# Where loads stand in a queue between table loads, and where two units stand in an MLP's last period

### What does this kernel compute?

```python
h_filt = (np.maximum(pos_emb @ w1, 0.0) @ w2) * np.exp(-0.01 * pos)[:, None]
u = x * v                                             # 12480 x 128
Uf = np.fft.rfft(u, n=2 * S, axis=1)
Hf = np.fft.rfft(h_filt, n=2 * S, axis=0)
y = x * np.fft.irfft(Uf * Hf[None], n=2 * S, axis=1)[:, :S, :]
h = y @ w_in;   y2 = np.maximum(h, 0.0) ** 2 @ w_out         # 128 -> 2048 -> 128
h = y2 @ w_in2; out = h / (1.0 + np.exp(-1.702 * h)) @ w_out2   # 128 -> 2048 -> 128
```

### Which lines change?

The first piece's x and v stand in the queue behind table pieces 5 and 6 - x behind the load of table piece 5 (`k == 5`), v behind that of table piece 6 - and no longer ahead of all of them. Pieces 5 and 6 stand behind the last table load. GpSimd begins with piece 0 of half 1 in group 5, where it was group 3. In the last full period UP2's units 6 and 7 stand at places 15 and 16, where they were at 16 and 17, and the empty place is the last.

```diff
-U_FIRST = 3
+U_FIRST = 5
+FIRST_U_AT = 5, 6
...
-        def load_u(h, i):
+        def load_u(h, i, both=(0, 1)):
             c = h * HC + i * PC
-            for to, rows in zip(x_and_v(h, i), (x_ch, v_ch)):
-                sp.dma_start(to, rows[:, c:c + PC, :]).then_inc(ld_u[i], 16)
+            for n in both:
+                sp.dma_start(x_and_v(h, i)[n], (x_ch, v_ch)[n][:, c:c + PC, :]).then_inc(ld_u[i], 16)
...
         stage_done(sp, "s1", 0)
-        load_u(1, 0)
         for k in range(RING, NG):
-            if k == NG - RING:
-                sp.wait_ge(u_folded, PIECES + 3 + 1)
-                load_u(1, 5)
             load_f(0, k)
-        sp.wait_ge(u_folded, PIECES + 4 + 1)
-        load_u(1, 6)
+            if k in FIRST_U_AT:
+                load_u(1, 0, (FIRST_U_AT.index(k),))
+        for i, consumed in ((5, 3), (6, 4)):
+            sp.wait_ge(u_folded, PIECES + consumed + 1)
+            load_u(1, i)
...
     U = len(ORDER)
+    IN_AT = ORDER.index((IN, 0))
+    AT_LAST = {IN_AT: (UP2, 6), IN_AT + 1: (UP2, 7), IN_AT + 2: (IN, 0)}
...
             return SECOND[p]
+        if real == NT - 1 and p >= IN_AT:
+            return AT_LAST[p]
```

### Where does the old version spend its time?

How to read it: one execution, slowest core, us unless ns; L and a number is a source line. 1 busy time by engine, 2 the same in 40 slices (tenths; PEclk the granted TensorE clock), 3 DMA queues, 4 the chain that set the end, 5 groups by cost and what they waited for, 6 DMA issues and landing times.

```text
span 1409.5 us, 22600 instructions
## 1 busy us (share of the span) xinstructions
PE 1397.7 (99%) x8342; PEld 1385.3 (98%) x8342; DVE 852.0 (60%) x1100; ACT 1000.8 (71%) x1428; POOL 189.0 (13%) x157
## 2 busy tenths in 40 slices
PE   9998999999999999999999999999999999999999
PEld 9998999999999999999999999999999999999998
DVE  6744636746666666666666666666666666666664
ACT  7654345556777777777777777777777777777776
POOL 5577405540000000000000000000000000000000
PEclk9999999999999999999999999999999999999999
DMA  8544333560000000000000000000000000000000
GB/s 267 140 113 109 106 100 106 162 187 21 19 19 19 18 13 12 12 18 18 18 18 18 18 18 18 18 18 18 18 18 18 18 18 18 18 18 18 6 7 13
DMA packets 32645, 63.74 MB, mean 45 GB/s; under 512 B 3964, under 2 KB 24876, under 8 KB 32348
## 3 DMA queue, kind: packets, MB, share of 16 engines
q1 hardware_dynamic: 32064, 62.76, 15.2%
q10 hardware_dynamic: 540, 0.42, 0.1%
HBM read 50.38 MB, written 6.39 MB: 40 GB/s over the span
## 4 chain that ended last, share of the span: by engine, by line
PE 96%; DMA 1%; ACT 1%; POOL 1%; DVE 0%; issue 0%; SPq 0%; ACTq 0%
PE ps L1204 26%; PE ps L1206 26%; PE ps L1205 25%; PE ps L884 5%; PE ps L449 4%; PE ps L900 4%; PE ps L947 3%; PE ps L953 3%; PE ps L925 1%; DMA f_ring<-in_fwd 1%; ACT big L646 1%; POOL big L400 0%; DMA big<-in_pos_by_pair 0%; PE ps L872 0%; POOL big L594 0%
## 5 line engine op out<-in xcount | busy, mean ns | idle before, releaser
L1192 DVE TENSOR_TENSOR act_lo<-act_f,act_hi 128x832 fp32r<-128x832 f32 x480 | 487.0, 1025 | 120.9 <-ACT act_hi L1148 112.6
L1204 PE MATMUL ps<-act_hi,w_hi 128*128 128x416 f32 x960 | 338.4, 353 | 0.7 <-DVE act_lo L1192 0.7
L1204 PE MATMUL ps<-in_hi,w_hi 128*128 128x416 f32 x960 | 336.6, 351 | 0.0
L1205 PE MATMUL ps<-act_lo,w_hi 128*128 128x416 f32 x960 | 336.2, 350 | 0.0
L1206 PE MATMUL ps<-act_hi,w_lo 128*128 128x416 f32 x960 | 336.0, 350 | 0.0
L1206 PE MATMUL ps<-in_hi,w_lo 128*128 128x416 f32 x960 | 335.6, 350 | 0.0
L1205 PE MATMUL ps<-in_lo,w_hi 128*128 128x416 f32 x960 | 335.0, 349 | 0.0
L1190 DVE CAST act_hi<-act_f 128x832 fp32r<-128x832 f32 x240 | 143.3, 597 | 291.9 <-ACT act_f L1143 291.9
L1138 ACT ACTIVATE relu<-ps 128x832 f32<-128x832 f32 x240 | 207.8, 866 | 130.7 <-PE ps L1206 126.6
L1145 ACT ACTIVATE act_f<-ps 128x832 f32<-128x832 f32 x240 | 207.2, 863 | 102.0 <-PE ps L1206 101.9
L1143 ACT ACTIVATE act_f<-relu 128x832 f32<-128x832 f32 x240 | 216.1, 900 | 22.1 <-ACT relu L1138 0.4
(11 more groups left out here) (74 smaller groups left out, 1097.9 us busy)
## 6 DMA issues: line engine op xcount, KB each, us to landing
f_ring<-in_fwd SPq DMA_DIRECT2D x52, 240.0 KB, 2.6
big<-in_inv SPq DMA_DIRECT2D x27, 338.0 KB
big<-in_x_by_channel SPq DMA_DIRECT2D x16, 390.0 KB
big<-in_v_by_channel SPq DMA_DIRECT2D x16, 390.0 KB
x_tile<-in_x_by_tile SPq DMA_DIRECT2D x30, 208.0 KB, 2.7
xy_tile<-big SPq DMA_DIRECT2D x60, 104.0 KB, 2.5
out<-yT SPq DMA_DIRECT2D x30, 208.0 KB, 1.9
big<-in_pos_by_pair SPq DMA_DIRECT2D x15, 208.0 KB, 5.1
```

The costliest lines, as they stand in the source:

```text
L1192: nc.vector.tensor_tensor(lo[:, :, :], f[:, :, :], hi[:, :, :].bitcast(F32), ALU.subtract)\
L1204: nc.tensor.matmul(to, w_hi[w][:, cols], hi, start=first, stop=False)
L1205: nc.tensor.matmul(to, w_hi[w][:, cols], lo, start=False, stop=False)
```

### How long did it take before?

| what | us |
|---|---|
| time, median of 3 | 1415.91 |
| two lowest of the 3 | 1415.41, 1415.91 |
| profiled execution, its own time | 1411.62 |
| profiled execution, span | 1409.5 |
| PE busy | 1397.7 (99%) |
| ACT busy | 1000.8 (71%) |
| DVE busy | 852.0 (60%) |
| POOL busy | 189.0 (13%) |
| table piece, issue to landing, median | 2.6 |

### What was predicted before the run?

TensorE was taken to bound the kernel nearly everywhere; 1.7 + 3.5 + 1.9 + 0.5 - 0.35 = 7.3 us took 1415.9 to 1408.6 us, between 1405.5 and 1412.5 us, with 0.98 for within 2%.

### What happened to the run time?

The kernel now needs 0.71% less time.

The changed kernel takes 1403.75 us (median of 4, 1403.59 to 1404.21), the kernel before 1415.41, 1415.91 and 1419.07 us beside it. The ratio is 0.9929 with a 95% interval of 0.9907 to 0.9951: 7 to 13 us, about 10 us, are gained, where 7.3 were forecast. The 2842.29 us of before is one execution that no other one resembles, and the ratio leaves it out. The profiled execution of the changed kernel took 1403.59 us, its span is 1401.5 us, 8.0 us under the span shown of before.

The account below looks back on a forecast made before the run.

Parts of the forecast that it names:

- The second wait: Step 2 of half 0: TensorE waits 3.5 us for a table piece issued only after the fold of piece 3; should vanish.
- 1.9 us of clock: Step 2 of half 0: granted clock at 0.50 slows two groups of eight matmuls; 1.9 us, going with the 3.5 us wait.
- The first wait: Step 2 of half 0: TensorE waits 1.7 us for a table piece behind 780 KB of x and v; should vanish.
- The sum of 7.3 us: Whole kernel: 1.7 + 3.5 + 1.9 + 0.5 - 0.35 = 7.3 us gained, from 1415.9 to 1408.6 us.
- The end of the last period: End of last full period: TensorE's 0.50 us wait for the second MLP's unit 7 goes, with units one place sooner.
- GpSimd's lateness: Last sum before step 3 of half 0: GpSimd some 0.35 us late, so 0.35 us of the gain come back.
- The rival: Step 2 of half 0: x and v only move the first wait to pieces 6 and 7; with its other half, 1417 us.
- Its other half: GpSimd's work, two groups later, delays step 3 and following table loads by as much as was gained; ends at 1417 us.

### Why the forecast gain was right in kind and too small in one term

**The main cause.** TensorE bounds the kernel, and in step 2 of half 0 it stood still twice for a table piece that was late in SyncE's queue. Putting the loads of x and v behind the tables took both waits away, and with them the slow clock behind them: step 2 lasts 70.8 us after, 77.8 and 82.7 us in two executions of before, and 84.3 us in one of before with only the last period changed. The mean granted clock says the same of the executions without a trace: 1.000 in every one of the changed kernel, 0.996 or less in 39 of 77 of the kernel before. The new order in the queue alone took the kernel from 1415.35 to 1404.76 us. The kernel before and the changed one differ by 10.6 us in medians of runs side by side.

**The second wait, forecast at 3.5 us and 1.9 us of clock: right.** With only pieces 5 and 6 moved behind the tables, the second wait, for table piece 22, was gone; the kernel that kept this wait alone was 5.55 us slower than the one with neither. It comes from a condition in the queue, the fold of piece 3: with this wait kept and GpSimd's folds two groups later, the wait grew from 3.83 to 9.14 us, and the kernel 6.2 us more. So the later start of GpSimd would have cost time had the loads not been moved behind the tables.

**The first wait, forecast at 1.7 us: the term that was too small.** The mechanism was right, x and v of piece 0 standing ahead of the table piece; with only these moved the wait was gone. The size was read from one execution that was among the fastest: 1411.62 us where the table of times had 1415.41 and 1415.91. In two executions with the same queue the wait was 4.15 and 4.77 us, and then the clock fell behind it too, 2.8 and 1.8 us more, which the execution read did not show at all. Taking this wait alone away gave 5.0 us in the median, and leaving it alone in place cost 3.5 us, not 1.7. Why its length differs is seen in part: of the 3.1 us between the execution of 1411.62 us and that of 1418.42 us, 0.6 are a later issue of pieces 1 to 4 (3.1 MB, still ahead in the queue) and 2.5 a longer time from there to the landing. Until 2 us before the table piece landed the rates were 209 and 205 GB/s, near each other; in the last 2 us the DMA engines were busy for 0.87 of the time in the one and 0.36 in the other. That fits a few of the 16 engines finishing late, which no run tested, and why they would is open. That the loads in front set the landing is shown: with x and v ahead the table piece landed after 6.9 to 10.0 us, with x alone after 5.5, with neither after 2.6 to 4.5.

The Trainium skill, "DMA: Bandwidth & Descriptors", section "Queues, rings and completion order", says that the descriptors of one issuing engine's queue are consumed in ring order on each DMA engine. The traces agree: that 240 KB table piece took 6.9 to 10.0 us to land with x and v of piece 0 ahead of it and 2.6 to 4.5 us without, the lower of which is what table pieces take in the median.

**From which number the gain is taken.** The sum of 7.3 us was of one execution, and was taken off the median, 1415.9. Off that execution's own time, 1411.62 us, it gives 1404.3 us; measured were 1403.75 us. Between the two profiled executions step 2 is 7.0 us shorter, where its terms in the sum give 6.75. So the sum was right for the execution it was read from; a gain of a fast execution was set against a median that holds longer waits, and the forecast time came out 4.9 us too long. The waits removed were not a fixed cost but nearly all of the time that varied: before spread from 1409.9 to 1420.3 us over its runs, the one of 2842.29 us left out, after from 1403.5 to 1404.7 us.

**The clock, told as the rows have it.** Behind idle times of TensorE of 2.60, 3.53, 3.76, 3.83, 4.15, 4.77 and 9.14 us the granted clock was at its lower level, 1.2 GHz, over parts of the next two to four groups of eight matmuls, 1.8 to 3.1 us lost each time; behind 1.69 us it stayed at 2.4 GHz. Length alone does not give the loss: 2.8 us behind an idle time of 4.15 us, 1.8 behind one of 4.77. Some 0.3 us of each are no matter of the clock, as 0.29 us idle at the full clock cost 0.56. With useless matmuls in the same two waits it did not fall, though the table piece landed as late as before, and 1.5 us came back in step 2 each time, 1.5 and 1.0 us in the medians. The Trainium skill, "TensorE: Matmul & The Clock Gate", section "What's actually happening", calls throttling the state that activity releases, with 1.2 and 2.4 GHz as its two levels; the runs with filled waits agree.

**The end of the last period, forecast at 0.5 us: right.** TensorE's wait for the second MLP's unit 7 is gone, and from step 3 of half 0 to the end the profiled executions with the new places last 1265.7 to 1265.8 us, those with the old ones 1266.4 to 1266.6 where nothing else waits: 0.7 us. The medians without and with the new places, 1404.76 against 1403.75 and 1403.89 us, agree with that.

**GpSimd's lateness, 0.35 us forecast as given back: right.** TensorE waits 1.15 us ahead of step 3 after, 0.81 us before. With GpSimd's first piece in group 4 or 3 it is 0.80 us again, and step 2 is 0.35 us shorter. A start in group 4 or 3 is the best version by the profile of step 2; the medians, 1403.65 and 1403.60 against 1403.89 us, do not separate it from the change.

**The rival, that the loads would only move the wait to table pieces 6 and 7:** no such wait exists in any run with the new order; the longest landing of a table piece there is 4.1 to 4.5 us. Its other half, that GpSimd's later work would eat up the gain, came to 0.35 us; only with piece 5 left ahead of table piece 22 did the later start cost that much: 1416.5 us, where this rival ended at 1417.

### What carries over to other kernels?

Before a profile is turned into a sum, look where its execution's own time stands among the measured ones. A wait for a transfer behind other transfers is a sample, not a constant: it was 1.7 us in one execution and 4.8 in another, and in the longer case the clock fell as well. The mean granted clock of every execution, where it is on record, tells which of them lost time to it. Order an in-order queue by when each load is needed, and put the loads that have to wait for a condition behind those that don't. Then check which engine's late work lands just ahead of the next stage.

### What did the runs show that was not expected?

- Executions of before differ by 10 us; those of each kernel without the first wait by 2.0 us at most. The one that keeps only the second wait (3.8 us) is as steady, 1410.2 to 1411.6 us.
- A wait's price is more than its length: 2.60 us idle cost 4.4 us, 3.83 us cost 5.75 us, since slow matmuls follow; 0.29 us cost 0.6 us. (Each against a step 2 of 70.47 us, without waits for tables.)
- VectorE's sum of 120x64 ended 0.07 to 0.09 us behind GpSimd's sum in five traces, whenever it had begun, and so took 0.79 us in two of them and 0.44 to 0.45 us in the others. The Trainium skill, "GPSIMD Engine Reference", section "1. Specifications", says that GpSimd shares its interfaces to SBUF with VectorE, with contention where VectorE's instruction has two inputs in SBUF; the sum has two, and the rows agree, though no run was made for it.
